# Two dense layers after windowed attention: x @ w_in as seven block products over 1024 tokens

### What is the reference?

```python
# attention: q, k, v (4, 8, 768, 64); each chunk of 32 queries sees 16 keys to the left,
# 8 to the right and 8 memory keys
scores = scale * np.matmul(q_c, k_full.transpose(0, 1, 3, 2))
a = softmax(scores)
out[:, :, c_start:c_end] = np.matmul(a, v_full)
x = out.transpose(0, 2, 1, 3).reshape(3072, 512)
# first layer: w_in (512, 2048), w_out (2048, 512)
h = x @ w_in
x = (h - np.tanh(h)) @ w_out
# second layer, same shapes
h = x @ w_in
out = (np.maximum(h, 0.0) + alpha * np.minimum(h, 0.0)) @ w_out
```

### Which lines change?

Tokens are taken in blocks of 1024, three blocks for each layer, and a block is the product of w_in (transposed) and x as 2 x 2 block matrices: hidden features f and f + 1, model features 0 to 255 and 256 to 511, tokens 0 to 511 and 512 to 1023. In place of eight block products there are seven, of sums of blocks (`sum_w` for the weights, `sum_x` for the tokens), and seven additions put the results together (`take_m1` and `sums`). A pair is two slices f and f + 1 of a block: 7 x 2 x 3 matmuls of 512 columns. Its hidden values of the first token half go to w_out while the next pair is computed (`near`), those of the second half are kept in `g_far` and go to w_out after the eighth pair (`far`), so w_out passes through SBUF twice in a block. The split operands no longer stay in SBUF: in the first block of each layer they are made (cast on ScalarE, subtraction on GpSimd or VectorE) and stored to DRAM, and later uses load them into rings of 8 (w_in, 256 KB each) and 4 (w_out, 512 KB each). In the first layer the gate's subtraction and the low part of the near half move from VectorE to GpSimd. Sixteen attention units, not six, come before the first product. The output is stored transposed, and no engine has a loop any longer: all blocks are unrolled.

```diff
--- before.py
+++ after.py
@@ -15,7 +15,6 @@
-T1 = 6 * QB
-NB1 = N_TOK // T1
-T2 = 512
-NB2 = N_TOK // T2
+T = 512
+TB = 2 * T
+NB = N_TOK // TB
+BLOCKS = 2 * NB
+NP = FT // 2
+UB = TB // QB
...
+NM = 7
+A_OF = {0: 0, 3: 3, 4: 1}
+S_OF = {1: 1, 2: 2, 5: 0, 6: 3}
+S_NEEDS = {1: 3, 2: 2, 5: 1, 6: 4}
+T_OF = {1: 1, 2: 2, 3: 3, 5: 0}
+WIR = 8
+WOR = 4
+GR = 4
+QK0, V0, P0 = 6, 8, 4
...
+            def fill_wi(q):
+                if q >= BLOCKS * NP * NM or q not in wi_fill:
+                    return
+                blk, at = divmod(q, NP * NM)
+                sp.wait_ge(m_done, q - WIR + 1)
+                if q - WIR in wi_out_n:
+                    sp.wait_ge(wi_out[q % WIR], 16 * wi_out_n[q - WIR])
+                if blk % NB == 1:
+                    sp.wait_ge(wi_out[q % WIR], 16 * wi_out_n[q - NP * NM])
+                sp.dma_start(wi[:, q % WIR, :, :].bitcast(F32), wi_scratch[(blk // NB) * NP * NM + at, :, :, :])\
+                    .then_inc(wi_in[q % WIR], 16)
...
+            def low_wi(k, i):
+                q = NM * ((k // NP) * NB * NP + k % NP) + i
+                pool.wait_ge(wi_hi_ready, NM * k + i + 1)
+                pool.tensor_tensor(wi[:, q % WIR, 1, :], w_operand(i), wi[:, q % WIR, 0, :].bitcast(F32),
+                                   ALU.subtract).then_inc(wi_lo_ready, 1)
...
+            def gate(pr, j, dst, src):
+
+                pool.wait_ge(th_ready, 4 * pr + j + 1)
+                pool.tensor_tensor(dst, src, th[:, j % 2, :], ALU.subtract).then_inc(g1_ready, 1)
+
+            def low_near(pr, e):
+                bk, p = divmod(pr, NP)
+                n = 2 * FT * bk + 2 * p + e
+                pool.wait_ge(g_hi_ready, n + 1)
+                pool.tensor_tensor(gs[:, n % GR, 1, :], h[:, pr % 2, 3 if e == 0 else 0, :],
+                                   gs[:, n % GR, 0, :].bitcast(F32), ALU.subtract).then_inc(g_near_ready, 1)
...
+            def three(dst, w, x, start, stop):
+
+                (w_h, w_l), (x_h, x_l) = w, x
+                pe.matmul(dst, w_h, x_h, start=start, stop=False)
+                pe.matmul(dst, w_h, x_l, start=False, stop=False)
+                return pe.matmul(dst, w_l, x_h, start=False, stop=stop)
+
+            def product(pr, i):
+                bk, p = divmod(pr, NP)
+                q = NM * pr + i
+                if i >= 3 or i == 1:
+                    before = pr - 1 if i < 2 else pr
+                    pe.wait_ge(sum_ready, NM * before + {3: 1, 4: 2, 5: 3, 6: 4, 1: 7}[i]) if before >= 0 else None
+                elif i == 2:
+                    pe.wait_ge(m1_ready, pr + 1)
+                elif pr >= 1:
+                    pe.wait_ge(sum_ready, NM * (pr - 1) + 6)
+                if bk % NB == 0:
+                    pe.wait_ge(wi_lo_ready, NM * (NP * (bk // NB) + p) + i + 1)
+                else:
+                    pe.wait_ge(wi_in[q % WIR], 16 * wi_fill[q])
+                if p == 0 and bk == 0:
+                    pe.wait_ge(x_lo0_ready, i + 1)
+                    pe.wait_ge(x_lo_ready, i + 1)
+                elif p == 0:
+                    pe.wait_ge(x_lo_ready, x_lo_count(bk) - NM + i + 1)
+                for t in range(2):
                     cols = slice(128 * t, 128 * t + 128)
+                    mm = three(m_ps[q % 2][:, :], (wi[:, q % WIR, 0, cols], wi[:, q % WIR, 1, cols]),
+                               (xc_hi[:, i, t, :], xc_lo[:, i, t, :]), t == 0, t == 1)
+                mm.then_inc(m_done, 1)
+
+            def project(bk, r, d, bank):
+
+                n = 2 * FT * bk + r
+                if d == 0:
+                    if r < FT:
+                        pe.wait_ge(g_near_ready, FT * bk + r + 1)
+                    else:
+                        pe.wait_ge(g_far_ready, FT * bk + r - FT + 1)
+                    if bk % NB == 0 and r < FT:
+                        pe.wait_ge(wo_lo_ready, FT * (bk // NB) + r + 1)
+                    else:
+                        pe.wait_ge(wo_in[n % WOR], 16 * wo_fill[n])
+                cols = slice(128 * d, 128 * d + 128)
+                mm = three(bank[:, :], (wo[:, n % WOR, 0, cols], wo[:, n % WOR, 1, cols]),
+                           (gs[:, n % GR, 0, :], gs[:, n % GR, 1, :]), r % FT == 0, r % FT == FT - 1)
+                if d == KT - 1:
+                    mm.then_inc(g_used, 1)
+                elif r % FT == FT - 1:
+                    mm.then_inc(y_done, 1)
...
+                        product(pr, i)
+                        if p >= 1:
+                            r = 2 * (p - 1)
+                            for d in {1: (0, 1), 2: (2, 3)}.get(i, ()):
+                                near(bk, r, d)
+                            if i >= 3:
+                                near(bk, r + 1, i - 3)
...
+            def take_m1(pr):
+                act.wait_ge(m_done, NM * pr + 1)
+                bk, p = divmod(pr, NP)
+                if p < 2:
+                    if bk == 0:
+                        act.wait_ge(x_lo0_ready, NM)
+                    act.wait_ge(x_lo_ready, x_lo_count(bk))
+                if pr >= 2:
+                    act.wait_ge(g_near_ready, 2 * (pr - 2) + 2)
+                act.copy(h[:, pr % 2, 0, :], m_ps[(NM * pr) % 2][:, :]).then_inc(m1_ready, 1)
...
+            def high_near(pr, e):
+                bk, p = divmod(pr, NP)
+                n = 2 * FT * bk + 2 * p + e
+                wait_gate(act, pr, e)
+                if n >= GR:
+                    act.wait_ge(g_used, n - GR + 1)
+                act.copy(gs[:, n % GR, 0, :], h[:, pr % 2, 3 if e == 0 else 0, :]).then_inc(g_hi_ready, 1)
...
+            def sum_w(k):
+
+                dve.wait_ge(wi_raw_in, 16 * (k + 1))
+                if k >= 1:
+                    dve.wait_ge(wi_lo_ready, NM * k)
+                a11, a12, a21, a22 = (wi_raw[:, n, :] for n in range(4))
+                s1, s2, s3, s4 = (w_sum[:, n, :] for n in range(4))
+                dve.tensor_tensor(s1, a21, a22, ALU.add).then_inc(w_sum_ready, 1)
+                dve.tensor_tensor(s3, a11, a21, ALU.subtract).then_inc(w_sum_ready, 1)
+                dve.wait_ge(w_sum_ready, 4 * k + 1)
+                dve.tensor_tensor(s2, s1, a11, ALU.subtract).then_inc(w_sum_ready, 1)
+                dve.wait_ge(w_sum_ready, 4 * k + 3)
+                dve.tensor_tensor(s4, a12, s2, ALU.subtract).then_inc(w_sum_ready, 1)
...
+            def sum_x(bk, c, j):
+
+                if j == 0:
+                    if bk == 0:
+                        dve.wait_ge(x0_ready, 8 * c + 8)
+                    elif bk < NB:
+                        dve.wait_ge(x_ready, UB * bk)
+                    else:
+                        dve.wait_ge(x_in, 16 * (bk - NB + 1))
+                    if bk >= 1:
+                        for e in range(4):
+                            wait_gate(dve, NP * bk - 1, e)
+                        dve.wait_ge(g_near_ready, FT * bk)
+                b11, b12, b21, b22 = x_half(0, 0, c), x_half(0, 1, c), x_half(1, 0, c), x_half(1, 1, c)
+                t1, t2, t3, t4 = (xt[:, n, :, piece(c)] for n in range(4))
+                if j == 1:
+                    dve.wait_ge(xt_ready, 8 * bk + 4 * c + 1)
+                if j == 3:
+                    dve.wait_ge(xt_ready, 8 * bk + 4 * c + 2)
+                dst, one, two = [(t1, b12, b11), (t2, b22, t1), (t3, b22, b12), (t4, b21, t2)][j]
+                dve.tensor_tensor(dst, one, two, ALU.subtract).then_inc(xt_ready, 1)
+
+            def low_x(bk, c, i):
+                dve.wait_ge(x_hi_ready, 2 * NM * bk + NM * c + i + 1)
+                dve.tensor_tensor(xc_lo[:, i, :, piece(c)], x_operand(i, c), xc_hi[:, i, :, piece(c)].bitcast(F32),
+                                  ALU.subtract).then_inc(x_lo_ready, 1)
+            def add(pr, i, dst, src):
+
+                dve.wait_ge(m_done, NM * pr + i + 1)
+                return dve.tensor_tensor(h[:, pr % 2, dst, :], m_ps[(NM * pr + i) % 2][:, :], h[:, pr % 2, src, :],
+                                         ALU.add)
+
+            def sums(pr, i):
+                bk, p = divmod(pr, NP)
+                done = NM * pr
+                if i == 1:
+                    dve.wait_ge(m1_ready, pr + 1)
+                    if pr >= 2:
+                        wait_gate(dve, pr - 2, 3)
+                    add(pr, 1, 1, 0).then_inc(sum_ready, 1)
+                elif i == 2:
+                    dve.wait_ge(sum_ready, done + 1)
+                    if pr >= 2:
+                        wait_gate(dve, pr - 2, 2)
+                    add(pr, 2, 2, 1).then_inc(sum_ready, 1)
+                elif i == 3:
+                    dve.wait_ge(sum_ready, done + 2)
+                    if pr >= 2:
+                        dve.wait_ge(g_near_ready, 2 * (pr - 2) + 1)
+                    add(pr, 3, 3, 2).then_inc(sum_ready, 1)
+                elif i == 4:
+                    add(pr, 4, 0, 0).then_inc(sum_ready, 1)
+                elif i == 5:
+                    dve.wait_ge(sum_ready, done + 3)
```

(95 more changed lines are left out.)

1129 lines of the change are left out of this document (661 added, 468 removed).

### What does the profiler show before the change?

One profiled execution on the slowest core, in us unless ns is written; L12 is line 12 of the kernel. 1 busy time (PEld: TensorE's weight loads), 2 busy tenths in 40 slices (PEclk: granted clock), 3 DMA queues, 4 the chain that ended last, 5 costly groups with the idle time before them and its releaser, 6 DMA issues.

```text
span 1194.3 us, 17951 instructions
## 1 busy us (share of the span) xinstructions
PE 1172.0 (98%) x7104; PEld 1053.9 (88%) x7104; DVE 561.2 (47%) x1058; ACT 290.1 (24%) x815; POOL 48.8 (4%) x44
## 2 busy tenths in 40 slices
PE   6999999998999989999999999999999999999998
PEld 5999999998999989999999888888888888888886
DVE  5554544543544535445457544443444443444443
ACT  5353232321322312323233211111111111111111
POOL 4452000000000000000000000000000000000000
PEclk8999999999999989999999999999999999999999
DMA  8432304004004031040044300010010010000000
GB/s 249 122 105 78 93 1 115 19 1 134 1 1 133 1 99 36 1 128 23 1 141 124 106 8 28 36 36 1 35 35 0 35 35 0 36 1 0 36 1 36
DMA packets 32566, 61.86 MB, mean 52 GB/s; under 512 B 3312, under 2 KB 7408, under 8 KB 32496
## 3 DMA queue, kind: packets, MB, share of 16 engines
q1 hardware_dynamic: 32496, 60.84, 16.2%
HBM read 48.24 MB, written 12.58 MB: 51 GB/s over the span
## 4 chain that ended last, share of the span: by engine, by line
PE 97%; DVE 1%; issue 1%; ACT 0%; DMA 0%; POOL 0%; POOLq 0%; DVEq 0%; SPq 0%
PE h_ps L305 45%; PE y_ps L305 44%; PE s_ps L313 3%; PE t_ps L328 2%; PE t_ps L320 2%; PE y_ps L328 0%; DMA qk_sb<-in_qk 0%; ACT prob L476 0%; PE h_ps L320 0%; POOL prob L290 0%; DVE pden L607 0%; PE h_ps L313 0%; ACT x_hi L488 0%; DVE nmax L603 0%; PE y_ps L320 0%
## 5 line engine op out<-in xcount | busy, mean ns | idle before, releaser
L630 DVE TENSOR_TENSOR g<-h_ps,th 128x384 f32<-128x384 f32 x128 | 71.4, 558 | 238.9 <-ACT th L499 238.9
L305 PE MATMUL h_ps<-x_hi,wi_hi 128*128 128x384 f32 x512 | 178.2, 348 | 2.2 <-issue 1.3
L305 PE MATMUL h_ps<-x_hi,wi_lo 128*128 128x384 f32 x512 | 173.1, 338 | 5.1 <-issue 5.1
L305 PE MATMUL y_ps<-g_hi,wo_hi 128*128 128x384 f32 x512 | 177.4, 347 | 0.2 <-DVE g_lo L635 0.2
L658 DVE TENSOR_SCALAR neg<-h_ps,alpha_sb 128x512 f32<-128x512 f32 x96 | 72.1, 751 | 224.5 <-PE h_ps L305 224.5
L305 PE MATMUL y_ps<-g_lo,wo_hi 128*128 128x384 f32 x512 | 173.4, 339 | 0.0
L305 PE MATMUL y_ps<-g_hi,wo_lo 128*128 128x384 f32 x512 | 173.0, 338 | 0.0
L305 PE MATMUL h_ps<-x_lo,wi_hi 128*128 128x384 f32 x512 | 172.6, 337 | 0.0
L510 ACT CAST g_hi<-g 128x512 fp32r<-128x512 f32 x96 | 59.7, 622 | 444.4 <-DVE g L661 444.4
L305 PE MATMUL y_ps<-wo_hi,g_hi 128*128 128x512 f32 x384 | 149.5, 389 | 0.2 <-DVE g_lo L664 0.2
L305 PE MATMUL h_ps<-y_hi,wi_hi 128*128 128x512 f32 x384 | 149.4, 389 | 0.0
(11 more groups left out here) (70 smaller groups left out, 1355.2 us busy)
## 6 DMA issues: line engine op xcount, KB each, us to landing
qk_sb<-in_qk SPq DMA_DIRECT2D x48, 320.0 KB, 5.2
v_sb<-in_v SPq DMA_DIRECT2D x48, 192.0 KB, 5.5
w_raw<-in_moe_w_in SPq DMA_DIRECT2D x32, 256.0 KB, 2.7
w_raw<-in_moe_w_out SPq DMA_DIRECT2D x32, 256.0 KB, 2.7
y_scratch<-y_sb SPq DMA_DIRECT2D x8, 768.0 KB, 4.6
y_raw<-y_scratch SPq DMA_DIRECT2D x6, 1024.0 KB, 5.5
out<-o_sb SPq DMA_DIRECT2D x24, 256.0 KB, 2.5
alpha_sb<-in_alpha SPq DMA_DIRECT2D x1, 8.0 KB, 3.6
```

The source lines that it names most:

```text
L305: mm = pe.matmul(ps, w, x, start=(n == 0 and p == 0), stop=(n == total - 1 and p == 2))
L630: dve.tensor_tensor(g1[:, :], h_ps[f % 2][:, 0:T1], th[:, :], ALU.subtract).then_inc(h_free, 1)
```

### How fast was the old version?

| what | value |
|---|---|
| time, median of 3 runs | 1197.88 us (1195.47 to 1197.95) |
| span of the profiled execution | 1194.3 us |
| TensorE matmuls (PE) | 1172.0 us busy, 98%, 7104 instructions |
| TensorE weight loads (PEld) | 1053.9 us, 88% |
| VectorE (DVE) | 561.2 us, 47% |
| ScalarE (ACT) | 290.1 us, 24% |
| GpSimd (POOL) | 48.8 us, 4% |
| DMA | 61.86 MB, mean 52 GB/s |
| chain that ended last | PE 97%, DVE 1%, issue 1% |

### What did the forecast say?

TensorE was taken to bound the kernel: start 58 + products 977 + stream attention 67 + end 4 + gaps 15 = 1121 us, and 3 for the run above the profile gave 1124 us, range 1098 to 1165.

### Did it help?

The kernel now needs 2.7% less time.

The changed kernel takes 1165.49 us (median of 4 runs, 1161.48 to 1166.81) against 1197.80 us (median of 4, 1195.47 to 1197.95) before. The ratio is 0.9727, with a 95% interval of 0.9706 to 0.9748: faster by 2.7%, some 32 us, where 74 were forecast. The time lies half a microsecond above the range of the prediction.

The account below looks back on a forecast made before the run.

Parts of the forecast that it names:

- its ground: Whole kernel: TensorE bounds it, and fewer, wider matmuls take 76.7 us off the path, 65 from the eighth product.
- The prediction's pace: Dense layers: one 512-column matmul issued every 226.2 ns, so 4320 of them take 977.2 us.
- The place of attention: Sixteen units before the first product, not six: start grows from 34 to about 58 us, 21 us leave the stream.
- a start of 34 us before: Kernel before: the time ahead of the first product was taken as 34 us.
- 1106 were forecast: Sum without gaps: start 58, products 977, stream attention 67 and end 4 us.
- the last term: Whole kernel: 15 us of gaps, unexplained in the kernel before (1179 of 1194 us explained), stay the same.
- tight in one block of six: Second layer's block with weights to split: VectorE has about 14 us per pair against 14.9 us of matmuls.
- the trap: Transfers: streaming asks for about 190 GB/s; 161 GB/s took a share of 0.48, so it should fit.
- 3 were forecast: Whole kernel: the measured run lies 3 us above the profile.

Follow-up runs that it names:

- the best version: Changed kernel plus earlier first mask, one-operation second-layer gate, two unsplit w_in buffers, x split earlier, four sums of x spread over four attention units: 1132.84 us, ratio 0.9456.

### Why was the prediction right and where it was wrong?

The forecast was 1124 us with a range of 1098 to 1165; 1165.5 us were measured. The direction and its ground were right, the size was not: 32 us of the forecast 74 arrived. Blocks are the six blocks of 1024 tokens in their order, and a pair is two of the 16 slices of hidden features.

**The main cause of the gain is the matmul count.** The dense layers go from 3072 matmuls of 384 columns and 2304 of 512 (1053.9 us at the old pace) to 4320 of 512 columns. The prediction's pace, 226.2 ns, held: single matmuls start 226.5 ns apart, so they take 978.6 us, 75.3 us less. With the six matmuls of the seventh product run twice (it then counts twice in the result), which is the matmul count of eight products, the kernel took 1211.0 us, slower than the 1197.8 us of before. With all else as it is, the rearrangement would have lost time without the product left out.

**The place of attention came out nearly right, in part by luck.** The prediction said 58 us to the first product, 24 us more than a start of 34 us before, and 2.1 us of TensorE for each unit in the stream. The trace has 61.6 us and (19.5 - 15.0)/2 = 2.25 us. But in the kernel before the first dense matmul started at 29.4 us, so the ten units cost the start 32.2 us and not 24; a base that was 4.6 us too late hid more than half of that. With 3 us after the last matmul, start, products, stream attention and end make 61.6 + 978.6 + 72.0 + 3.3 = 1115.5 us where 1106 were forecast: 9.5 us of the miss.

**The step that failed is the last term, "I keep 15 us of such gaps".** It measured 1164.1 - 1115.5 = 48.6 us. The prediction took over the gaps of the old kernel, where TensorE waited for nearly nothing, although the new one hangs on VectorE in six of seven products: two PSUM banks for the products, each freed by an addition but for the first product's copy on ScalarE. It saw that VectorE's work, some 14 us beside 14.9 us of matmuls, is "tight in one block of six" and gave that no price. The work was as forecast (13.9 to 14.4 us of VectorE in each of four pairs of block 4); what it cost was missing. By block, over 163.1 us of matmuls and the attention units:

| block | over it, us | what it was |
|---|---|---|
| 1 | 17.3 | first pair 29.0 us where 14 do: x is split on VectorE after attention; second pair 2.1 |
| 2 | 2.9 | 1.5 of it: the first mask behind the first sum in VectorE's queue |
| 3 | 0.8 | |
| 4 | 19.2 | late unsplit weights, and VectorE's work |
| 5, 6 | 4.2, 4.2 | first pairs (1.9 us each): gates of two operations and seven sums; second pairs (1.6 each): TensorE's lower clock |

In block 4, the largest loss, two causes act together, and the experiments separate them. VectorE stood 11.2 us at the sum of weights, since the unsplit w_in has one buffer: its load is issued only when the pair before has read it, lands 5.1 us later (the median of the 16 such loads), and was needed sooner. With a second buffer and the earlier load alone the block took 171.2 in place of 182.3 us (180.1 to 182.3 in kernels that leave it as it was); with the gate in one VectorE operation alone, 173.8 us; with both (and the first mask earlier, which acts elsewhere) 164.5 us. In the kernel with that gate alone blocks 5 and 6 took 163.7 and 163.8 us, 1.9 us of the 3.5 in the first pair by the gate and 1.6 us by the clock. And as a cross-check, doubling one product's matmuls cost 10.1 to 10.8 us in blocks 2 and 3 but 1 to 3 us in block 4: there TensorE wasn't the limit.

**The lower clock after a wait is not a third cause in block 4, but it is the 1.6 us in blocks 5 and 6.** In block 4 of the changed kernel the granted clock was 0.97, with 0.91 in the worst 20 us. The starts of matmuls show it; this is TensorE's timeline after a wait of 2.1 us:

```profile
657.04 0.50 PE L578 MATMUL m_ps<-xc_hi,wi 128*128 128x512 f32 x1 [2.08 <-DVE h L992]
657.38 0.58 PE L579 MATMUL m_ps<-xc_lo,wi 128*128 128x512 f32 x1
657.75 0.63 PE L580 MATMUL m_ps<-xc_hi,wi 128*128 128x512 f32 x1
658.18 0.63 PE L578 MATMUL m_ps<-xc_hi,wi 128*128 128x512 f32 x1
658.61 0.63 PE L579 MATMUL m_ps<-xc_lo,wi 128*128 128x512 f32 x1
```

They start 427 ns apart in place of 226.5, the lower clock level of 1.2 GHz, until 660.7. The Trainium skill has this behaviour in "TensorE: Matmul & The Clock Gate", section "HAM oscillation — how this bites in real kernels": waits put TensorE back at the lower clock, and the next stretch starts at it. The trace agrees for this wait, though the page tells it of longer waits, for transfers; but here it doesn't follow each time. With only the mask moved forward, which changes nothing in block 4, a wait of 2.1 us at the same place was not followed by the lower clock, and the window of the block is

```profile
634.60:816.20 181.60, 168.02 (x722) 1.00 0.68 236
```

TensorE was idle for 13.6 us there in place of 10.4, and the block took 181.6 us in place of 182.3. So in this block the lower clock used up time in which TensorE would otherwise have waited for VectorE, and no price of it can be told from the 2 us by which the block differs between traces. Where nothing else holds TensorE it does cost: the second pairs of blocks 5 and 6 took 16.7 us with the clock at 1.2 GHz from 838.3 to 841.7 and from 1005.6 to 1009.0 us. In the five kernels with seven products and the gate in two operations TensorE waits 1.8 us ahead of each of these pairs. After four of the ten waits the clock fell, and those pairs took 16.7 us; after six it didn't, and they took 15.1. Why the same wait is followed by it only sometimes stays open. With the gate in one operation the wait is 0.2 us, and the clock fell after none of twelve.

**The large price of block 1 is waiting and lower clock; how it divides between them is open.** VectorE splits the second half of x after the last attention unit, in turns with ScalarE, and TensorE waited 6.1 us for a mask queued behind that. The first pair in the changed kernel, and then in the best version (TensorE's busy us and matmuls, then clock, DMA share and GB/s):

```profile
61.60:90.60 29.00, 20.98 (x130) 0.67 0.36 122
```

```profile
60.50:83.60 23.10, 18.34 (x130) 0.86 0.45 153
```

The changed kernel's TensorE was idle for 8.0 us. A mean clock of 0.67 is 19 us at 1.2 GHz; 6.5 of them were idle, and 12.5 us of work at half speed cost 6.3 us. With the 14 us that makes 28.3 of 29.0. In three other traces with the same code the pair took 30.4 us with less lower clock (0.78 as the mean in the one of the second buffer) and more idle time (11.4 us), so the lower clock here too stands partly in the place of waiting. Moving the mask forward took the first pair from 29.0 or 30.4 to 26.6 us, and splitting the first half of x earlier as well took it to 23.1, from 25.2 or 26.6. In the best version 2.7 us of the 4.8 idle are TensorE's wait for the first product's copy, which must wait for the end of the splitting because its buffer overlies the sums of x. Another place for that buffer wasn't tried.

**Transfers, which might have been the trap, were none.** Streaming takes the DMA from 52 to 215 GB/s. Still the third block ran at 163.9 us with a DMA share of 0.66, and with the waits mended block 4 ran at 164.5 us with 0.75. Bandwidth cost nothing; one late load in a queue that is served in order did.

The account of the whole: matmuls -75.3 us; attention and start +9.7 (start 29.4 to 61.6, stream 94.5 to 72.0 at 2.25 us a unit); gaps, which are what is left over in either span, from 13.2 to 48.6, +35.4. Together these are the 30.2 us between the two spans. The 9.5 us above and 33.6 us of gaps over the 15 kept make the miss of 41.5 us, less 1.6 us because the time lies 1.4 us above the profiled span where 3 were forecast.

With both repairs of block 4, the mask and the split earlier and the sums of x spread, the kernel took 1132.8 us, a ratio to the kernel before of 0.9456 (0.9443 to 0.9469). The idea was worth 5.4%, and half of that had been lost, most of it where TensorE had to wait for VectorE's queue.

### What carries over to other kernels?

When an algorithm trades TensorE's work for additions, price the engine that takes the additions at the places where its queue also holds a wait for a load: at 75% busy VectorE cost 19 us in a block, because its wait and its work add up. Don't carry over the old kernel's idle time as the new one's; count for each stretch what must happen before the PSUM bank is free again. Before an idle time or a lower clock is called a cause, look at a trace of the same code without it: here the block took 182 us with the lower clock and without it. And to see which engine limits a stretch, add a known amount of TensorE work (288 matmuls here, in all): the stretch where it is free is the one to mend.

### What did the runs show of the hardware?

Some of VectorE's operations grow when GpSimd works at the same time. In the changed kernel the second operation of the gate (128x512, two inputs in SBUF) took at most 0.69 us in the 73 cases with no GpSimd operation beside it, and 1.03 to 1.67 us in the 23 cases with one. The first operation of the gate, with one input in SBUF, took at most 0.49 us in the 42 cases alone and up to 1.58 us beside GpSimd. VectorE's addition with one input in PSUM stayed at 0.69 us in all 336 cases, 189 of them beside GpSimd. The timelines of VectorE and then of GpSimd in the same microseconds:

```profile
654.13 1.66 DVE L1037 SCALAR_TENSOR_TENSOR h<-h,th 128x512 f32<-128x512 f32 x1
655.71 2.00 DVE L992 TENSOR_TENSOR h<-m_ps,h 128x512 f32<-128x512 f32 x3
```

```profile
653.77 1.47 POOL L488 TENSOR_TENSOR gs<-h,gs 128x512 fp32r<-128x512 f32 x1
655.20 1.18 POOL L471 TENSOR_TENSOR wi<-w_sum,wi 128x256 fp32r<-128x256 f32 x1
```

VectorE's operation starts at 654.1, GpSimd's ends at 655.2, and VectorE ends 0.55 us later. "SBUF — State Buffer" of the Trainium skill, section "Who interferes with whom", says that a VectorE instruction with two SBUF inputs contends with a GpSimd instruction that reads SBUF, and that one with at most one SBUF input doesn't, unless it runs in a two-port performance mode. The trace agrees for the gate's second operation and for the addition; the gate's first operation is slowed with one SBUF input, so it is no case of the plain rule, and no view shows in which mode it ran. In block 4 this made VectorE's work longer by some 14 us of 137, an estimate from the means of the gate's operations there (0.60, 0.97 and 1.05 us) against 0.48 and 0.69 alone. Moving 11.5 us of subtractions from VectorE to GpSimd took only 3.6 us from VectorE's busy time, since the gate's first operations grew from 19.2 to 26.5 us.

The start isn't the same from trace to trace: in eight traces of kernels that are the same up to there, the first product came between 56.0 and 62.5 us. The granted clock of 30 to 60 us was 0.77 and 0.79 in the two slowest and 0.91 to 0.94 in the others. That isn't all, since the one with 0.94 came third slowest, at 60.2 us. What decides when the clock falls there was not settled: without the 3.2 us wait of TensorE at 41 us it still fell at 51 to 54 us, among the short waits between attention units.
